# Attention and two MLPs in one launch: the order of turns, memory products and weighted values in the attention steps

## The edit

Three parts. The turned maxima of heads 6 and later have a place of their own in the last 128 columns of the second bank of `ps_v` and a semaphore of their own; VectorE copies them as soon as they are turned and waits for the scores only after that. In the steps of TensorE, the even head does: output turned, values of rows 0 to 2, keys turned, values of row 3; the odd head does: queries turned, values of rows 0 to 2, memory, values of row 3. ScalarE's steps follow the same order. And the even head's second rows of scores stand ahead of `cross(h, 2)` and no longer behind it.

```diff
+    NEG_ALONE = 6
+    def maxima_psum(h):
+        return ps_v[:, 1, 512 - P:512] if h >= NEG_ALONE else ps_s[:, NEG_AT:NEG_AT + P]
@@ def turn_keys
-                need(pe, xT_done, p - 5)
+                if p > 4:
+                    pe.wait_ge(xT_done, p - 4)
@@ def turn_queries
-            elif p == 4:
+            elif p > 3:
                 pe.wait_ge(k_lo_done, p + 1)
-            elif p > 4:
-                pe.wait_ge(t_mem_done, p - 1)
+                need(pe, xT_done, p - 4)
@@ def turn_output
-            pe.wait_ge(k_lo_done, min(p + 6, NPAIR))
+            pe.wait_ge(k_lo_done, min(p + 5, NPAIR))
@@ def memory
-            pe.wait_ge(qT_copied, min(p + 3 if p < 3 else p + 2, NPAIR))
+            pe.wait_ge(qT_copied, min(p + 3, NPAIR))
@@ TensorE, def first_rows
-                ins = pe.transpose(ps_s[:, NEG_AT:NEG_AT + P], least[(h - 1) % 2][:, :], ident[:, :])
+                ins = pe.transpose(maxima_psum(h), least[(h - 1) % 2][:, :], ident[:, :])
+                if h >= NEG_ALONE:
+                    ins.then_inc(neg_turned, 1)
@@ def weigh_values
+                if h + 3 >= NEG_ALONE:
+                    pe.wait_ge(neg_done, min(h + 3, HEADS))
@@ TensorE, def steps
                     cross(h, 1)
+                if ahead and even:
+                    second_rows(h + 2)
+                if here:
                     cross(h, 2)
-                if ahead:
+                if ahead and not even:
                     second_rows(h + 2)
...
+                if even and is_pair(pr - 2):
+                    turn_output(pr - 2)
+                if not even and is_pair(pr + 3):
+                    turn_queries(pr + 3)
+                if behind:
+                    weigh_values(h - 1, (0, 1, 2))
                 if even and is_pair(pr + 3):
                     turn_keys(pr + 3)
-                elif even and is_pair(pr - 2):
-                    turn_output(pr - 2)
                 if not even and is_pair(pr + 1):
                     memory(pr + 1)
                 if behind:
-                    weigh_values(h - 1, (0, 1, 2, 3))
+                    weigh_values(h - 1, (3,))
                 if behind and even:
                     weigh_last(pr - 1)
-                if not even and is_pair(pr + 3):
-                    turn_queries(pr + 3)
-                if even and is_pair(pr + 3) and is_pair(pr - 2):
-                    turn_output(pr - 2)
@@ ScalarE, def steps: copy_output ahead of round_keys, copy_queries ahead of the features
@@ VectorE, def first_rows
-            dve.wait_ge(scored, 3 * min(h, HEADS) + 1)
+            if h < NEG_ALONE:
+                dve.wait_ge(scored, 3 * h + 1)
+            else:
+                dve.wait_ge(neg_turned, h - NEG_ALONE + 1)
...
-                dve.tensor_copy(negT[rows, :], ps_s[rows, NEG_AT:NEG_AT + P]).then_inc(neg_done, 1)
+                dve.tensor_copy(negT[rows, :], maxima_psum(h)[rows, :]).then_inc(neg_done, 1)
...
             if h < HEADS:
+                dve.wait_ge(scored, 3 * h + 1)
```

More of the change, by code:

```diff
@@ L207, in attention @@
     t_mem_done, t_loc_done = sem("t_mem_done"), sem("t_loc_done")
+    neg_turned = sem("neg_turned")
     x_done, x_turned, xT_done = sem("x_done"), sem("x_turned"), sem("xT_done")
@@ L618, in first_rows @@
             if is_head(h - 1):
-                ins = pe.transpose(ps_s[:, NEG_AT:NEG_AT + P], least[(h - 1) % 2][:, :], ident[:, :])
+                ins = pe.transpose(maxima_psum(h), least[(h - 1) % 2][:, :], ident[:, :])
+                if h >= NEG_ALONE:
+                    ins.then_inc(neg_turned, 1)
             if h < HEADS:
                 rows_of_scores(h, 4)
-                ins = rows_of_scores(h, 1)
-            ins.then_inc(scored, 1)
+                rows_of_scores(h, 1).then_inc(scored, 1)
         def second_rows(h):
@@ L948, in steps @@
                     exp_weights(h, 3)
+                if even and is_pair(pr - 2):
+                    copy_output(pr - 2)
                 if even and is_pair(pr + 3):
                     round_keys(pr + 3)
-                elif even and is_pair(pr - 2):
-                    copy_output(pr - 2)
+                if not even and is_pair(pr + 3):
+                    copy_queries(pr + 3)
                 if is_pair(pr + 2):
@@ L959, in steps @@
                         feature_exp(pr + 2)
[L960 to L963, removed]
         def let_go():
```

## What the kernel has to compute

```python
B, H, S, D = (4, 8, 576, 64)
scores = scale * np.matmul(q, k.transpose(0, 1, 3, 2))      # float32
scores = np.where(causal, -1000000000.0, scores)
scores = scores - scores.max(-1, keepdims=True)
a = np.exp(scores)
a /= a.sum(-1, keepdims=True) + 1e-09
local = np.matmul(a, v)
q_p = phi(q)                                                # elu + 1
mem_ret = np.einsum('bhsd,bhde->bhse', q_p, M_prev)
mem_norm = np.einsum('bhsd,bhd->bhs', q_p, z_prev)[..., None] + 1e-06
mem_out = mem_ret / mem_norm
g = 1.0 / (1.0 + np.exp(-beta))[None, :, None, None]
return (g * mem_out + (1 - g) * local).astype(np.float32)
# then x = (B*S, H*D): squared-ReLU MLP (512, 2048, 512), SoLU MLP with layer norm (512, 1024, 512)
```

## Where the time went without the edit

| what | value |
|---|---|
| median of 3 runs | 834.71 us (834.61 to 835.36) |
| the profiled execution's own time | 835.16 us |
| its span in the profile | 833.4 us |
| TensorE matmul (PE) busy | 810.6 us, 97% |
| weight load (PEld) busy | 705.8 us, 85% |
| VectorE busy | 508.3 us, 61% |
| ScalarE busy | 345.6 us, 41% |
| GpSimd busy | 339.5 us, 41% |
| granted TensorE clock | 1.00 |
| PE busy in 60 to 150 us | 81.88 of 90.00 us |
| PE busy in 150 to 240 us | 84.33 of 90.00 us |
| PE busy in 240 to 300 us | 60.00 of 60.00 us |

### Profiler output for the unedited kernel

How to read it: one execution, slowest core, us unless ns; L and a number is a source line. 1 busy time by engine, 2 the same in 40 slices (tenths; PEclk the granted TensorE clock), 3 DMA queues, 4 the chain that set the end, 5 groups by cost and what they waited for, 6 DMA issues and landing times.

```text
span 833.4 us, 14574 instructions
## 1 busy us (share of the span) xinstructions
PE 810.6 (97%) x5630; PEld 705.8 (85%) x5630; DVE 508.3 (61%) x1052; ACT 345.6 (41%) x608; POOL 339.5 (41%) x453
## 2 busy tenths in 40 slices
PE   8999999999999999999999999999999999999998
PEld 7778888888888888888888889999998888888886
DVE  7876666666758655333533344345777977777762
ACT  6766666666622223222322232233346434334431
POOL 6656565657789970000000000003368844433300
PEclk9999999999999999999999999999999999999999
DMA  8586767674523330000000000000102000000001
GB/s 152 129 175 134 168 136 168 135 163 98 126 65 114 109 106 1 1 0 1 1 1 0 1 1 1 1 1 0 52 26 76 26 26 23 16 26 26 22 18 50
DMA packets 86371, 49.45 MB, mean 59 GB/s; under 512 B 65056, under 2 KB 73248, under 8 KB 86304
## 3 DMA queue, kind: packets, MB, share of 16 engines
q1 hardware_dynamic: 83760, 47.94, 23.9%
q10 hardware_dynamic: 2544, 0.59, 0.4%
HBM read 27.28 MB, written 4.72 MB: 38 GB/s over the span
## 4 chain that ended last, share of the span: by engine, by line
PE 86%; DVE 9%; ACT 3%; issue 2%; POOL 0%; DVEq 0%; POOLq 0%
PE ps_h L1296 8%; PE ps_h L1298 8%; PE ps_y L1313 8%; PE ps_y L1312 8%; PE ps_h L1297 8%; PE ps_y L1311 8%; PE ps_r L1765 4%; PE ps_r L1764 4%; PE ps_r L1763 4%; DVE spent L1008 4%; PE ps_hid L1700 3%; PE ps_hid L1698 3%; PE ps_hid L1699 3%; PE ps_s L593 3%; PE ps_x L659 2%
## 5 line engine op out<-in xcount | busy, mean ns | idle before, releaser
L1413 DVE TENSOR_TENSOR xT<-xT 128x512 f32<-128x512 f32 (+1 forms) x80 | 61.4, 767 | 127.6 <-ACT xT L1371 127.6
L1597 POOL TENSOR_TENSOR win<-stage,win 128x512 fp32r<-128x512 f32 x2 | 2.6, 1296 | 282.4 <-ACT win L1832 282.4
L1313 PE MATMUL ps_y<-g_hi,wout 128*128 128x512 f32 (+1 forms) x320 | 117.5, 367 | 0.0
L1312 PE MATMUL ps_y<-g_lo,wout 128*128 128x512 f32 (+1 forms) x320 | 117.5, 367 | 0.0
L1311 PE MATMUL ps_y<-g_hi,wout 128*128 128x512 f32 (+1 forms) x320 | 117.4, 367 | 0.0
L1377 ACT ACTIVATE g_hi<-xT 128x512 fp32r<-128x512 f32 (+1 forms) x80 | 47.2, 590 | 135.2 <-DVE xT L1415 135.2
L1296 PE MATMUL ps_h<-x_hi,win 128*128 128x512 f32 (+1 forms) x280 | 103.0, 368 | 0.0
L1298 PE MATMUL ps_h<-x_hi,win 128*128 128x512 f32 (+1 forms) x280 | 102.8, 367 | 0.0
L1297 PE MATMUL ps_h<-x_lo,win 128*128 128x512 f32 (+1 forms) x280 | 102.8, 367 | 0.0
L1371 ACT ACTIVATE xT<-ps_h 128x512 f32<-128x512 f32 (+1 forms) x80 | 44.2, 552 | 139.1 <-PE ps_h L1298 139.0
L1418 DVE TENSOR_TENSOR g_lo<-xT,g_hi 128x512 fp32r<-128x512 f32 (+1 forms) x80 | 65.0, 812 | 52.5 <-ACT g_hi L1377 52.5
(11 more groups left out here) (220 smaller groups left out, 1810.4 us busy)
## 6 DMA issues: line engine op xcount, KB each, us to landing
stacked<-cut SPq DMA_DIRECT2D x56, 288.0 KB, 4.9
out<-res SPq DMA_DIRECT2D x18, 256.0 KB, 2.0
v_raw<-in_v SPq DMA_DIRECT2D x32, 128.0 KB, 2.8
stage<-in_moe_w_in SPq DMA_DIRECT2D x16, 256.0 KB, 2.7
stage<-in_moe_w_out SPq DMA_DIRECT2D x16, 256.0 KB, 2.7
k_raw<-in_k SPq DMA_DIRECT2D x28, 128.0 KB, 2.6
q_raw<-in_q SPq DMA_DIRECT2D x28, 128.0 KB, 3.6
stage<-in_moe_w_in SPq DMA_DIRECT2D x4, 512.0 KB, 3.4
```

The source lines that it names most:

```text
L1312: pe.matmul(out, wout[:, f, HI, w], g_lo[:, r, 0:n], start=False, stop=False)
L1313: ins = pe.matmul(out, wout[:, f, LO, w], g_hi[:, r, 0:n], start=False, stop=(f == FT - 1))
L1413: dve.tensor_tensor(r, r, r, ALU.mult).then_inc(square_done, 1)
```

## On the chip

Change in run time: -0.25%.

| | before | changed |
|---|---|---|
| median of 20 runs | 835.35 us (834.61 to 836.2) | 833.26 us (832.54 to 834.33) |
| ratio to the kernel before | | 0.9975, interval 0.9968 to 0.9982 |
| the profiled execution's own time, span | 835.16, 833.4 us | 832.96, 831.2 us |
| TensorE busy in 60 to 100 us | 36.23 us | 38.61 us |
| TensorE busy in 100 to 150 us | 45.64 us | 48.21 us |

The kernel is faster by a quarter of a per cent, 2.1 us where 9.3 were forecast. All of it is won in the attention, 2.9 us up to the first matmul of the MLPs. That matmul starts at 234 us in the kernel before, so the attention takes less of the time than the 270 us given above; the waits listed for 30 to 290 us are those of the attention all the same, as TensorE has none in the list from 231 us on.

A forecast was written before the change was run, and what follows sets the result against it. TensorE was taken to set attention's pace, hardly waiting except for its one turning bank `ps_t`. From 834.7 us, 12.1 us of waits go and 2.8 us (0.25 us x 11 pairs) come back: 825.4 us, range 821.5 to 831.0.

The forecast's parts named there:

- The waits that go: TensorE in attention: 11 waits before turning the output (6.5 us) and 11 before turning the queries (5.6 us) vanish, 12.1 us.
- The copies: ScalarE's 0.65 us copies from `ps_t`, hand-over some 0.15 us, under about 0.80 us of values: about 0.1 us lost at each.
- The way that the forecast saw to a slower kernel: ScalarE's last exponential delays both copies half a microsecond, TensorE waits as before, second rows cost 0.3 us a pair: 838 us; slower 0.06.
- TensorE's own work does not change: TensorE in attention: reordering the groups, with values split around keys or memory, leaves its own work unchanged, so no cost counted.
- The maxima: Even head's earlier second rows cost 0.05 us a pair while maxima take 0.73 us; their own bank lets VectorE start slightly sooner.

## Afterwards

### Why the forecast of 825.4 us was wrong and the change gained only 2.1 us

The forecast had the direction right and the size wrong by a factor of over four. The changed kernel takes 833.26 us, 0.9975 of the kernel before (0.9968 to 0.9982), and the range of 821.5 to 831.0 us missed it. Below, an even or odd step is TensorE's work for an even or odd head, from one turn of the maxima to the next, and two steps make a pair.

**The waits that go: right.** The forecast took away TensorE's 6.5 us before the turn of the output and its 5.6 us before the turn of the queries, 12.1 us in all. Both are gone from the list of waits.

**The copies: right mechanism, too small a term.** The forecast let ScalarE's copies of 0.65 us, with 0.15 us for the hand-over, run under 0.80 us of values, and gave back 0.1 us at each, 2.2 us in all. Measured was more: the next user of the turning bank starts 1.01 us after the values. With the copies cut to 128 of 576 columns it starts after 0.85 and 0.81 us, the steps get 0.13 and 0.19 us shorter, 3.5 us in all by the trace, and the kernel took 829.42 us, 3.8 us less than the changed one. This is the largest single cause of the lost gain. The hand-overs, to ScalarE and back, take 0.36 us and not 0.15: ScalarE begins the output 0.22 and the queries 0.11 us after the values' start; it was done with the output at 160.78 us and TensorE began the keys at 160.92; it was done with the queries at 153.94, and the memory products began at 154.19. None of this stands in the list of waits: the end of a matmul in the profile is a model, what is left of the wait between two rows is at most 0.14 us here, and no bracket stands at it. It is read from the starts of the groups. The Trainium skill says of this view (Perfetto Trace Analysis, "Tensor Engine Instruction (MATMUL, LD_WEIGHTS)") that the end that is shown is estimated from the instruction's size, "a model, not a measurement". The trace agrees: the values' row ends at 160.78 (159.91 + 0.87), 0.14 us before the keys start at 160.92, while with short copies the keys start 0.81 us after the values, 0.06 us before their row ends; the wait is 0.20 us, and no wait is listed. The way that the forecast saw to a slower kernel, ScalarE still at its exponentials when the two tiles are turned, did not come: ScalarE stood idle for 0.29 and 0.46 us just before the two copies.

**"TensorE's own work does not change": this step failed.** It put at nothing what cost 2.8 us in the steps that repeat, and this is the largest error of the sum. The matmuls are the same, but the memory products, of full width, now cut the half-width values of the odd step in two (half-width: placed in one half of the array by `tile_position`). In two late steps without queries, where no copy is waited for, the memory products and the values took 2.67 us divided and 2.42 us undivided, 0.25 us a step. In the steps that repeat it is as much: with short copies, where nothing is waited for, the odd step from its last rows of scores on takes 3.60 us, against 3.34 before without the listed wait. The even step did not pay: TensorE went from full to half width and back twice in it before, as the output's last matmuls are half-width too, and does so twice now; in the odd step it was once and is now twice. The mechanism was tried by itself: one full-width matmul added between half-width ones made the kernel 4.3 us slower than the same matmul added among full-width ones (839.98 against 835.64 us), 0.35 us at each place. The Trainium skill has a rule for it (TensorEngine Tiling (Array Packing), "Key Properties"): changing the tiling mode drains TensorE. The traces agree, with 0.35 us for one change there and back. By the rule the order of the groups had a price, and it was the place to look before calling the work unchanged.

**The maxima: the sign was wrong for their bank, and the cost too small.** The forecast counted 0.05 us a pair for them, with a small gain from their own bank in it. The two stretches from the turned maxima to the last rows of scores are 0.05 to 0.06 us (odd) and 0.14 us (even) longer, 0.20 us a pair. In the odd step VectorE now does the keys just when the maxima are turned, and its first maximum starts 1.34 us after the turn (149.35 to 150.69), where it was 1.15 (152.09 to 153.24); with the even step lengthened by the matmul between values it starts after 0.83 us, and the odd stretch is back at 2.85 us. So this too is a wait that is not listed. The bank is worth nothing in these steps: with the maxima back in the scores' bank they take as long, and the kernel took 833.03 us, ratio 0.9974, as VectorE is still at `t_mem` or at the keys when the maxima are turned; only the two late odd steps get 0.32 us longer each without it. And in the even step the earlier second rows of scores give up a wait for an exponential and take one for a maximum: with them back in their old place the listed wait for the maxima falls from 2.5 to 0.6 us, nearly every even step gets 0.08 us shorter, the first one 0.35 us, 1.1 us in all by the trace, and the time goes from 833.26 to 832.42 us, a difference within the intervals.

**The two ends of the stretch** were not in the forecast. The first even step that turns an output won nothing: it lost its wait, and its stretch of scores got 0.35 us longer by a wait of 0.62 us for the maxima (7.27 us before and after). The two late odd steps had no wait to lose and got 0.4 us longer each, 0.14 us of it a wait for `t_loc`, VectorE's reading of the weighted values, that the memory products had covered. With the old order in these two steps alone they take 5.54 and 5.56 us and not 5.94 and 5.95. The two late even steps got 0.15 and 0.08 us longer by the maxima.

By whole steps: 11 odd ones gained 0.06 us each and 10 even ones 0.32, 3.9 us together; the late ones lost 1.0 us. That is the 2.9 us by which the first matmul of the MLPs came earlier; the end of the kernel came 2.1 us earlier. By the measured terms: 12.1 gained, less 3.5 for the copies, 0.25 x 11 = 2.8 for the divided values, 2.6 for the maxima in all steps and 0.8 in the late odd steps, leaves 2.4 us. So the main cause is this: the order that spread the four uses of the turning bank took two long waits off TensorE and put in their place a copy whose two hand-overs its cover is too short for (3.5 us), one more change of the array's width there and back (2.8 us and more in the late steps), and maxima that are taken later (2.6 us). What stays open is the half microsecond between this sum and the 2.9 us. The listed waits were probably a little too short, as the modelled ends reach into them: the output's turn stood 1.36 us behind the start of the last values, which take 0.69 us when nothing is waited for, and 0.60 us were listed where this gives 0.67.

### What to carry to other kernels

When a wait is to be covered by work of the waiting engine, count the copy and both hand-overs against the cover's true length, and look for it afterwards in the starts of the groups; when TensorE's busy time rises (here from 45.03 to 48.27 us in 50) and the work takes nearly as long as before, waits hide in it that the view no longer names. Work that is cut into pieces to serve as cover isn't free on TensorE when full-width pieces go between pieces placed in a half of the array: here 0.25 to 0.35 us each time. Count these changes in the old and the new order before calling the work the same. A buffer that lets an engine start earlier is worth nothing while that engine is still busy with something else.

### What the runs showed of the hardware

- One fp32 matmul of 128x128 added among full-width ones cost TensorE 0.22 us, and the trace has two rows for it; 0.06 to 0.1 was expected.
- One full-width matmul between matmuls placed in a half of the array by `tile_position` (`128*64` in the rows) cost 0.57 us, 0.35 of it for the change there and back. Where the full-width group ended in half-width matmuls of its own, as the memory products do, dividing the values cost 0.25 us. Two matmuls of 64 columns without `tile_position`, also `128*64` in the rows, took 0.08 us together between full-width ones.
- A weight load started 0.17 us ahead of its matmul among full-width ones (161.08 and 161.25 us), and together with it behind half-width ones (166.03 us).
- From the end of ScalarE's 0.65 us copy to the start of the matmul that waited for it passed 0.14 us (keys) and 0.25 us (memory products), and from the start of the values behind the turn to the start of the copy 0.22 and 0.11 us: 1.01 us in all both times.
